# Second up projection: product 4 in front of product 3 in every quad

## The diff under test

The three middle products of a quad are made in the order of a tuple. It is (2, 3, 4) for the first up projection, as before, and (2, 4, 3) for the second. The table that says after how many finished products a given one is done follows the same tuple. Nothing else is changed: PE's waits stay with their products, and ScalarE and VectorE keep their order.

```diff
-def products_done(quads):
+def products_done(quads, middle):
 
     order = [(0, 0), (0, 1)]
     for q in range(quads):
-        order += [(q, 2), (q, 3), (q, 4)]
+        order += [(q, n) for n in middle]
         if q + 1 < quads:
             order += [(q + 1, 0), (q + 1, 1)]
         order += [(q, 5), (q, 6)]
...
-               stores, temps, v_temp, join, done=None, blocks=BATCH, cols=HALF):
+               stores, temps, v_temp, join, done=None, blocks=BATCH, cols=HALF, middle=(2, 3, 4)):
...
         up2 = up(2, 3, 3, 8, ((7, 0, 1), (4, 5, 6)), xs2_hi, xs2_lo, [block_views(x2_raw)] * BLOCKS2,
...
-                 None, BLOCKS2, WIDE)
+                 None, BLOCKS2, WIDE, (2, 4, 3))
...
                 for q in range(u.total):
-                    product(u, q, 2)
-                    product(u, q, 3)
-                    product(u, q, 4)
+                    for n in u.middle:
+                        product(u, q, n)
                     if q + 1 < u.total:
                         product(u, q + 1, 0)
                         product(u, q + 1, 1)
```

More of the change, by code:

```diff
@@ L119 @@
     groups: int
+    middle: tuple
     blocks: int
@@ L317, in up @@
                 inner = [sem(f"{x}{tag}") for x in ("items_hi", "items_ready", "t_made", "c11_joined", "joined")]
-            return Up(weights, groups, blocks, cols, first_piece, banks, slots_hi, slots_lo, raw, t2, t3, t4, results, places,
-                      stores, temps, v_temp, join, done or products_done(blocks * weights * groups),
+            return Up(weights, groups, middle, blocks, cols, first_piece, banks, slots_hi, slots_lo, raw, t2, t3, t4, results, places,
+                      stores, temps, v_temp, join, done or products_done(blocks * weights * groups, middle),
                       *inner[:3], *both[:5], inner[3], *both[5:], inner[4],
```

## What the kernel has to compute

```python
def _moe_ref(x, w1, w2, w3, w_out):
    a = x @ w1
    b = x @ w2
    h = a * b @ w3
    return (h @ w_out).astype(np.float32)

def _moe2_ref(x, w1, w2, w3, w_out):      # x: 3072 x 512, w1..w3: 512 x 768, w_out: 768 x 512
    h = np.maximum(np.maximum(x @ w1, x @ w2), x @ w3)
    return (h @ w_out).astype(np.float32)

def reference(**kwargs):
    attn_out = _attn_ref(**attn_kwargs)    # q, k, v: 4 x 8 x 768 x 64
    B, H, S, D = attn_out.shape
    x = np.ascontiguousarray(attn_out.transpose(0, 2, 1, 3)).reshape(B * S, H * D)
    x = _moe_ref(x=x, **moe_kwargs)
    return _moe2_ref(x=x, **moe2_kwargs)
```

## Baseline

| | before |
|---|---|
| time, median of 3 runs | 829.41 us (829.22 to 830.12) |
| profiled execution: its own time | 827.57 us |
| profiled execution: span | 825.8 us |
| PE (TensorE matmul) busy | 815.3 us, 99% |
| PEld (TensorE weight load) busy | 754.2 us, 91% |
| DVE (VectorE) busy | 594.3 us, 72% |
| ACT (ScalarE) busy | 279.0 us, 34% |
| POOL (GpSimd) busy | 198.1 us, 24% |
| granted TensorE clock | 1.0 of full speed over the span |
| up2 matmuls (three lines) | 378 of each, 128x512, mean 391, 389 and 389 ns |

### Its profile

How to read it: one execution, slowest core, us unless ns; L and a number is a source line. 1 busy time by engine, 2 the same in 40 slices (tenths; PEclk the granted TensorE clock), 3 DMA queues, 4 the chain that set the end, 5 groups by cost and what they waited for, 6 DMA issues and landing times.

```text
span 825.8 us, 14163 instructions
## 1 busy us (share of the span) xinstructions
PE 815.3 (99%) x5517; PEld 754.2 (91%) x5517; DVE 594.3 (72%) x970; ACT 279.0 (34%) x529; POOL 198.1 (24%) x174
## 2 busy tenths in 40 slices
PE   9999999999999999999999999899999999999998
PEld 7889989999999999999999988687888888899998
DVE  5868676885666677788877866987566856787664
ACT  5566561230130222345554423131002201334541
POOL 0035431132231423223210402522023052212000
PEclk9999999999999999999999999999999999999999
DMA  9759993124224246388798399897887584559772
GB/s 351 324 185 366 348 342 127 73 96 182 88 98 160 96 139 240 116 288 324 253 332 287 127 384 398 316 376 292 346 308 273 183 333 179 170 178 356 229 253 103
DMA packets 82963, 198.59 MB, mean 240 GB/s; under 512 B 5200, under 2 KB 48080, under 8 KB 78928
## 3 DMA queue, kind: packets, MB, share of 16 engines
q1 hardware_dynamic: 82896, 197.68, 65.5%
HBM read 124.79 MB, written 72.88 MB: 239 GB/s over the span
## 4 chain that ended last, share of the span: by engine, by line
PE 95%; DMA 2%; DVE 2%; SPq 1%; issue 0%; ACT 0%; DVEq 0%
PE bank L880 30%; PE bank L882 29%; PE bank L881 29%; PE bank L925 2%; PE bank L977 2%; DMA kt_sb<-qkv 1%; PE bank L1011 1%; PE bank L941 1%; DMA k_sb<-qkv 1%; DVE m_slot L1479 0%; PE bank L892 0%; SPq L490 0%; DVE temp L1594 0%; DVE h_set L1628 0%; PE bank L899 0%
## 5 line engine op out<-in xcount | busy, mean ns | idle before, releaser
L799 POOL TENSOR_TENSOR h_set<-h_set 128x384 f32<-128x384 f32 (+1 forms) x91 | 108.8, 1195 | 344.5 <-DVE h_set L1646 162.8
L880 PE MATMUL bank<-xs_hi,m_slot 128*128 128x512 f32 x378 | 147.8, 391 | 4.1 <-DVE v_temp L1594 3.2
L880 PE MATMUL bank<-xs_hi,w_hi 128*128 128x384 f32 x448 | 150.0, 335 | 0.0
L881 PE MATMUL bank<-xs_lo,w_hi 128*128 128x384 f32 x448 | 149.7, 334 | 0.0
L882 PE MATMUL bank<-xs_hi,w_lo 128*128 128x384 f32 x448 | 149.7, 334 | 0.0
L881 PE MATMUL bank<-xs_lo,m_slot 128*128 128x512 f32 x378 | 147.1, 389 | 0.0
L882 PE MATMUL bank<-xs_hi,m_slot 128*128 128x512 f32 x378 | 147.1, 389 | 0.0
L1594 DVE TENSOR_TENSOR h_set<-h_set,bank 128x384 f32<-128x384 f32 (+1 forms) x125 | 75.2, 601 | 64.6 <-PE bank L882 50.9
L1594 DVE TENSOR_TENSOR temp<-temp,bank 128x384 f32<-128x384 f32 (+1 forms) x134 | 80.2, 605 | 52.8 <-PE bank L882 52.6
L1188 ACT ACTIVATE h_set<-bank 128x384 f32<-128x384 f32 (+1 forms) x50 | 26.5, 531 | 230.6 <-PE bank L882 199.9
L880 PEld LDWEIGHTS bank<-xs_hi,m_slot 128*128 128x128 f32 x378 | 70.9, 188 | 21.2 <-DVE v_temp L1594 3.9
(11 more groups left out here) (112 smaller groups left out, 1356.3 us busy)
## 6 DMA issues: line engine op xcount, KB each, us to landing
h_raw<-h_scratch SPq DMA_DIRECT2D x98, 384.0 KB, 5.5
m_slot<-m_scratch SPq DMA_DIRECT2D x18, 1792.0 KB, 9.2
h_scratch<-h_set SPq DMA_DIRECT2D x25, 768.0 KB, 3.6
m_scratch<-m_slot SPq DMA_DIRECT2D x9, 1792.0 KB, 13.4
h_scratch<-h_set SPq DMA_DIRECT2D x16, 576.0 KB, 2.9
h_scratch<-h_set SPq DMA_DIRECT2D x9, 1024.0 KB, 7.0
k_sb<-qkv SPq DMA_DIRECT2D x12, 512.0 KB, 6.0
q_sb<-qkv SPq DMA_DIRECT2D x12, 512.0 KB, 6.8
```

What stands on the lines that cost most here:

```text
L799: return nc.gpsimd.tensor_tensor(dst, a, b, ALU.subtract)
L880: nc.tensor.matmul(dst, w_hi, v_hi, start=first, stop=False, skip_group_check=True)
L881: nc.tensor.matmul(dst, w_hi, v_lo, start=False, stop=False, skip_group_check=True)
```

## Forecast, written ahead of the run

The prediction took TensorE, busy 99% of the span, as the limit. To 829.41 us it added a net loss of 0.84 us at the first block boundary and 0 at the second, giving 830.2 us, range 828.7 to 831.8 us.

## On the chip

Change in run time: +0.3%.

The change takes 831.03 us (median of 9 runs, 828.93 to 832.53) against 829.12 us (9 runs) before. The ratio is 1.003, with a 95% interval of 1.0016 to 1.0044, so the kernel is slower; the medians stand 1.9 us apart. The ratios in this document come with their intervals and are not the quotients of the two medians, which would be 1.0023 here.

What follows compares the result with a forecast made beforehand.

Steps and rivals of the forecast that it cites:

- The largest wait, 3.2 us for v: Second up projection: TensorE's 3.2 us wait for v_temp was expected to stay, as an earlier product 4 can't shorten VectorE's queue.
- The result of product 3 is wanted late: Each quad: product 3, 1.36 us later, releases only the c11 join or copy, whose bank is wanted two quads later.
- The wait for item 4 grows by a product, 1.36 us: First block boundary, quad 9: with product 4 in front, TensorE's 0.76 us wait also takes in product 3's 1.36 us.
- Product 6 of the quad used to wait for VectorE's c22 and gives part back: Quad 9: product 6 starts at 571.4 us instead of 570.56 us, leaving a net loss of 0.84 us.
- The second block boundary costs nothing: Second block boundary: starting v earlier, after VectorE's 0.77 us idle, about cancels the longer wait; put at 0.
- The sum, 830.2 us: Whole kernel: 829.41 + 0.84 = 830.2 us; chances 0.72 within 0.2%, 0.20 slower, 0.08 faster by over 0.2%.

## Afterwards

### Why the prediction was right in its range and its cause, and short in its size

The main cause of the slowdown is one wait. The stage is a row of 27 quads, each of seven products (0 to 6) of six matmuls, 1.36 us a product. In quad 9, the first of the second block of tokens, product 4 needs the low part of its operand, item 4. VectorE makes that late, behind work that waits for a copy on ScalarE, which waits for a store. Product 3 used to fill 1.36 us of that time. With product 4 in front TensorE stands still 2.2 us instead of 0.8 us. The new order in quad 9 alone took 829.93 us (ratio 1.0029), all of the loss; with the new order everywhere but in quads 9 and 18 the kernel took 827.12 us (ratio 0.9994), none of it. The old order with product 3 merely held until item 4 was ready took 830.64 us (ratio 1.003). And the new order with item 4 made sooner took 827.25 us (ratio 0.9988). The first three runs place the loss, and the last removes it without touching TensorE's order. Whether the item made sooner would also gain something in the old order was not run.

- **The largest wait, 3.2 us for v (VectorE's sum of products 0, 1 and 4), would stay.** It did: 3.2 us in the profile after. In the eight profiles it is 2.6 to 3.2 us where quad 5 has the old order and 2.4 to 3.2 us where it has the new. v of quad 5 starts at 528.55 us, before at 528.64 us, at the end of an unbroken VectorE queue that a late weight piece (515.10 us) starts. An earlier product 4 has nothing to shorten there.
- **The result of product 3 is wanted late, so its being later costs nothing in ordinary quads.** Right: with 25 quads in the new order the ratio is 0.9994 (0.998 to 1.0008).
- **The wait for item 4 grows by a product, 1.36 us.** Right: compared matmul by matmul with before, the delay grows by 1.40 us there.
- **Product 6 of the quad used to wait for VectorE's c22 and gives part back, 0.52 us, net loss 0.84 us.** Right for the wait, a little high in size: the give-back was 0.47 us in the profile after, so wait and give-back make 0.93 us there. Four profiled executions with the full clock behind the wait show the net loss undisturbed: 0.71 us in a second profile of the change, 0.41 us with the new order in quad 9 alone, 0.70 us with product 3 held, 0.85 us with the wait filled by other matmuls.
- **The second block boundary costs nothing.** Right: after against before, the delay grows by 0.35 us there and falls back by as much within the same quad.
- **The sum, 830.2 us, a gain or loss within 0.2% as the likeliest case.** This step missed: the medians stand 1.9 us or 0.23% apart (the ratio is 1.003), over the bound. The time, 831.03 us, is inside the stated range of 828.7 to 831.8 us, but the sum, 0.84 us of loss, is under half of the loss measured. It priced the longer wait as if nothing followed it, with TensorE's clock at 2.4 GHz throughout.

A term that the sum lacked is the clock. In the profile after, the 2.17 us wait is followed by 3.4 us at a granted clock of 0.50, which cost 1.47 us; before, the wait of 0.76 us at that place was followed by a clock of 1.00. It doesn't happen each time: a second profile of the change has a wait of 2.1 us and a clock of 1.00 behind it. Of the executions of the kernels whose profile shows an item wait of 1.8 us or more (the change twice, quad 9 alone, product 3 held), 18 of 45 have a mean granted clock of 0.996 or less, what two half-clock stretches in one execution make (an earlier wait of 2.4 to 3.2 us, which all the kernels have, is often followed by one). Where it is under 1 us or gone, it is 5 of 94 (before 58, and 12 each of the kernels with the old order in quads 9 and 18, with item 4 made sooner, and with the wait filled). With the wait filled by six matmuls of no use, product 4 being just as late, the kernel took 828.39 us beside 829.56 us for the change on the same chip, and the clock lost, (1 - clock) x span, averaged 0.96 us instead of 2.55 us. The Trainium skill (TensorE: Matmul & The Clock Gate, Part 1) makes the gate depend on recent activity, and the direction of these numbers agrees with it.

What stays open is how much of the 1.9 us is clock. That the wait makes the loss is shown. That a low clock is more frequent with the longer wait is shown by the counts. Its share of the time is not: the intervals of the filled kernel and the change overlap, the mean clock is given to 0.001, which is 0.8 us of this span, and the kernels disagree. In the two measurements of the change the clock lost averaged 2.76 and 2.55 us, against 1.80 us (35 executions) and 1.44 us (23 executions) of the kernel before, which would be about half of the 1.9 us. But with product 3 held it was only 0.55 us over the 1.80 us, and with the new order in quad 9 alone 0.34 us, while their medians were 2.3 and 1.6 us over before. With the 0.70 and 0.41 us that their profiles show for the wait, about 1 us of each remains that no run explains.

### What to carry to other kernels

When products in an in-order queue are swapped, look first at the places where the queue already waits: what now stands behind a wait used to fill it, and the wait grows by just that piece. Here the swap was free in 25 quads, and the one whose operand came late made the whole loss. When a wait on TensorE grows, give what may follow it a term and a range of its own, by reading the granted clock behind the existing waits over several executions; one profiled execution may happen to show none of it.

### What the runs showed that was not expected

Two executions with the same 3.2 us wait at the same place ran the matmuls behind it at a granted clock of 1.00 in one (before) and of 0.50 in the other (after). Over all eight profiles the length of that wait doesn't tell which: half clock followed waits of 2.4, 2.6, 2.9, 2.9 and 3.2 us, the full clock waits of 2.6, 2.6 and 3.2 us. Over 35 executions of the kernel before, the mean granted clock lay between 0.994 and 1.000 and the time between 825.04 and 832.44 us; the medians were 826.50 us for the 6 with a clock of 1.000 and 829.24 us for the 9 with 0.997. In the 23 others of the kernel before, the medians were 826.60 us for the 4 with 1.000 and 828.70 us for the 6 with 0.997. Part of the scatter of this kernel's time goes along with the granted clock.
